# A gated MLP's second activation: the SiLU evaluation on ScalarE becomes a sigmoid on ScalarE and a multiplication on VectorE

## The diff under test

In layer 1 ScalarE evaluates a sigmoid where it evaluated SiLU. It writes the sigmoid to the tile `sg`, which layer 1 did not use, and a new VectorE instruction `silu(c)` multiplies it by the linear gate. `hidden(c)` and the release of the bank of the gate of quarter 21 in layer 1 wait for that product (`silu_done`). Layer 0 computes as before.

```diff
--- before.py
+++ after.py
@@ -229,6 +229,7 @@
         copied = sem("copied")
         summed = sem("summed")
         sig_done = sem("sig_done")
+        silu_done = sem("silu_done")
         h_done = sem("h_done")
         s_made = sem("s_made")
         part_added = sem("part_added")
@@ -253,6 +254,9 @@
 
         def n_hid(qq, w, c):
             return 8 * qq + 4 * w + HID[c] + 1
+
+        def n_silu(qq, w, c):
+            return n_hid(qq - QN // 2, w, c)
 
         def n_hop(qq, pr, c):
             return len(HOPS) * qq + HOPS.index((pr, c)) + 1
@@ -638,8 +642,10 @@
                                 pe.wait_ge(c21_done, 2 * pq + side + 1)
                             elif side == 1:
                                 pe.wait_ge(h_done, n_hid(pq, pw, 21))
+                            elif place(pq)[0] == 0:
+                                pe.wait_ge(sig_done, n_hid(pq, pw, 21))
                             else:
-                                pe.wait_ge(sig_done, n_hid(pq, pw, 21))
+                                pe.wait_ge(silu_done, n_silu(pq, pw, 21))
                         elif pr == 6:
                             pe.wait_ge(copied, n_copied(qq, w, 1, side))
                         elif pr == 7:
@@ -838,19 +844,26 @@
                                 act.wait_ge(part_added, n_part(pq, c, side))
                         nc.scalar.activation(dst, X(side), ACT.Copy).then_inc(copied, 1)
 
-                    def gated(c):
+                    def sigmoid(c):
 
                         if c == 21:
                             act.wait_ge(slot_done, n_slot(qq, w, 4, 0))
                         else:
                             act.wait_ge(summed, n_summed(qq, w, c, 0))
                         src = {11: p_buf[:, 0], 22: u3_buf[:, 0], 21: X(0), 12: u2_buf[:, 0]}[c]
-                        dst = c21_buf if c == 21 else src
-                        if c == 21 and g > 0 and pw < 2:
-                            act.wait_ge(h_done, n_hid(pq, pw, 21))
-                        elif c == 21 and g > 2:
-                            act.wait_ge(h_done, n_hid(pq, 1, 21))
-                        nc.scalar.activation(dst, src, (ACT.Sigmoid, ACT.Silu)[l]).then_inc(sig_done, 1)
+                        if l == 0:
+                            dst = c21_buf if c == 21 else src
+                            if c == 21 and g > 0 and pw < 2:
+                                act.wait_ge(h_done, n_hid(pq, pw, 21))
+                            elif c == 21 and g > 2:
+                                act.wait_ge(h_done, n_hid(pq, 1, 21))
+                        else:
+                            dst = sg[:, {11: 0, 22: 1, 21: 0, 12: 1}[c]]
+                            if c in (21, 12):
+                                act.wait_ge(silu_done, n_silu(qq, w, {21: 11, 12: 22}[c]))
+                            elif n_silu(qq, w, c) > 4:
+                                act.wait_ge(silu_done, n_silu(qq, w, 11) - 1)
+                        nc.scalar.activation(dst, src, ACT.Sigmoid).then_inc(sig_done, 1)
 
                     def copy_c21(side):
                         t, half = RES_AT[21]
@@ -920,7 +933,7 @@
                         if s == 7:
                             copy(7, 0)
                             if w < 2:
-                                gated(11)
+                                sigmoid(11)
                             if is_late(u + 1):
                                 unit_kv_qT(u + 1)
                             if w == 2 and prepares:
@@ -930,7 +943,7 @@
                         if s == 9:
                             copy(7, 1)
                             if w < 2:
-                                gated(22)
+                                sigmoid(22)
                             if is_late(u + 1):
                                 unit_sq(u + 1)
                             if w == 1 and prepares:
@@ -939,12 +952,12 @@
                                 split_x(nxt, 6)
                         if s == 10:
                             if w < 2:
-                                gated(21)
+                                sigmoid(21)
                                 hop_split(1, w)
                             elif p == 0:
                                 copy_c21(0)
                         if s == 11 and w < 2:
-                            gated(12)
+                            sigmoid(12)
                         if s == 12 and w == 2 and p == 0:
                             copy_c21(1)
                         if s == 13 and is_late(u):
@@ -1068,10 +1081,20 @@
                         nc.vector.tensor_tensor(res[:, t, half, side], X(side), res[:, t, half, side], ALU.add
                                                 ).then_inc(c21_done, 1)
 
+                    def silu(c):
+                        src = {11: p_buf[:, 0], 22: u3_buf[:, 0], 21: X(0), 12: u2_buf[:, 0]}[c]
+                        dst = c21_buf if c == 21 else src
+                        dve.wait_ge(sig_done, n_hid(qq, w, c))
+                        nc.vector.tensor_tensor(dst, src, sg[:, {11: 0, 22: 1, 21: 0, 12: 1}[c]], ALU.mult
+                                                ).then_inc(silu_done, 1)
+
                     def hidden(c):
                         gate = {11: p_buf[:, 0], 22: u3_buf[:, 0], 21: c21_buf, 12: u2_buf[:, 0]}[c]
                         val = {11: p_buf[:, 1], 22: u3_buf[:, 1], 21: X(1), 12: u2_buf[:, 1]}[c]
-                        dve.wait_ge(sig_done, n_hid(qq, w, c))
+                        if l == 0:
+                            dve.wait_ge(sig_done, n_hid(qq, w, c))
+                        else:
+                            dve.wait_ge(silu_done, n_silu(qq, w, c))
                         if c == 21:
                             dve.wait_ge(slot_done, n_slot(qq, w, 4, 1))
                         else:
@@ -1115,20 +1138,28 @@
                         total(11, 1)
                         if units:
                             total(22, 1)
+                        if l == 1:
+                            silu(11)
                         hidden(11)
                         if w == 1:
                             hop_split(6, 0)
                         if not units:
                             total(22, 1)
+                        if l == 1:
+                            silu(22)
                         hidden(22)
                         if is_late(u + 1):
                             unit_norm(u + 1)
                         if w == 1 and prepares:
                             split_x(nxt, 2)
+                        if l == 1:
+                            silu(21)
                         total(12, 0)
                         hidden(21)
                         hidden_s1(w)
                         total(12, 1)
+                        if l == 1:
+                            silu(12)
                         hidden(12)
                     else:
                         hop_split(1, 1)
```

## The program it belongs to

```python
def _attn_ref(q, k, v, g_norm):          # q, k, v: (8, 8, 576, 64)
    kv = np.einsum('bhsd,bhse->bhde', k, v)
    out = np.einsum('bhsd,bhde->bhse', q, kv)
    rms = np.sqrt(np.mean(out * out, axis=-1, keepdims=True) + 1e-06)
    return (out / rms * g_norm).astype(np.float32)

def _moe_ref(x, w_gate, w_val, w_out):   # x: (4608, 512), w: 512x1536, 512x1536, 1536x512
    gate = 1.0 / (1.0 + np.exp(-(x @ w_gate)))
    val = x @ w_val
    return (gate * val @ w_out).astype(np.float32)

def _moe2_ref(x, w_gate, w_val, w_out):
    g = x @ w_gate
    silu = g * (1.0 / (1.0 + np.exp(-g)))
    val = x @ w_val
    return (silu * val @ w_out).astype(np.float32)

# result: _moe2_ref(_moe_ref(attention output as 4608 x 512, ...), ...)
```

## Where the time went without the edit

| what | value |
|---|---|
| median of 3 runs | 1859.66 us (1858.72 to 1862.0) |
| profiled execution: own time / span | 1862.0 us / 1860.2 us |
| PE busy in the span | 1768.1 us (95%) |
| VectorE (DVE) busy | 1227.8 us (66%) |
| ScalarE (ACT) busy | 893.4 us (48%) |
| GpSimd (POOL) busy | 465.2 us (25%) |
| mean granted TensorE clock | 0.986 |

### One profiled run, no edit

How to read it: one execution, slowest core, us unless ns; L and a number is a source line. 1 busy time by engine, 2 the same in 40 slices (tenths; PEclk the granted TensorE clock), 3 DMA queues, 4 the chain that set the end, 5 groups by cost and what they waited for, 6 DMA issues and landing times.

```text
span 1860.2 us, 30746 instructions
## 1 busy us (share of the span) xinstructions
PE 1768.1 (95%) x11184; PEld 1723.4 (93%) x11184; DVE 1227.8 (66%) x1849; ACT 893.4 (48%) x1677; POOL 465.2 (25%) x374
## 2 busy tenths in 40 slices
PE   6898999999999999999998899999999999999997
PEld 5797898899999999999997899998999999999997
DVE  3566767777766668656668777777756668755554
ACT  3555555554544445444444544544544445544444
POOL 5623323313311125111135211113311124211111
PEclk9999999999999999999999899999999999999999
DMA  8777587556665566665655444447655566554452
GB/s 204 211 229 233 170 272 225 178 185 230 219 207 191 187 216 216 220 208 203 207 181 198 166 176 174 174 177 242 218 201 205 187 209 201 190 184 182 179 184 82
DMA packets 201558, 368.49 MB, mean 198 GB/s; under 512 B 49856, under 2 KB 161472, under 8 KB 201408
## 3 DMA queue, kind: packets, MB, share of 16 engines
q1 hardware_dynamic: 201408, 366.53, 58.9%
HBM read 234.36 MB, written 130.55 MB: 196 GB/s over the span
## 4 chain that ended last, share of the span: by engine, by line
PE 62%; issue 14%; DVE 7%; DMA 7%; POOL 6%; SPq 2%; ACT 1%; POOLq 0%; DVEq 0%; ACTq 0%
PE ps L681 59%; POOL arena L1261 2%; DMA wops<-in_v_dram 2%; DVE arena L1062 1%; DVE hop L1023 1%; DVE xo L971 1%; DMA wops<-in_moe_w_gate_dram 1%; DMA arena<-x 1%; PE ps L591 1%; DVE arena L1080 1%; PE ps L624 1%; DMA x<-wops 1%; POOL wops L1187 1%; POOL wops L1184 1%; POOL rrms L1179 1%
## 5 line engine op out<-in xcount | busy, mean ns | idle before, releaser
L681 PE MATMUL ps<-xo,wa 128*128 128x384 f32 x6048 | 1088.6, 338 | 14.1 <-ACT arena L839 12.8
L681 PEld LDWEIGHTS ps<-xo,wa 128*128 128x128 f32 x6048 | 1054.0, 189 | 19.2 <-ACT arena L839 15.7
L839 ACT ACTIVATE arena<-ps 128x384 f32<-128x384 f32 x648 | 317.6, 491 | 605.8 <-PE ps L681 594.4
L1062 DVE TENSOR_TENSOR arena<-ps,arena 128x384 f32<-128x384 f32 x648 | 351.7, 553 | 383.6 <-PE ps L681 295.7
L681 PE MATMUL ps<-hop,wb 128*128 128x384 f32 x3024 | 557.3, 341 | 37.6 <-DVE arena L1080 17.1
L681 PEld LDWEIGHTS ps<-hop,wb 128*128 128x128 f32 x3024 | 533.4, 191 | 51.2 <-DVE arena L1080 17.1
L1023 DVE TENSOR_TENSOR hop<-arena,hop 128x384 fp32r<-128x384 f32 (+1 forms) x396 | 306.0, 795 | 45.8 <-ACT hop L821 40.3
L1261 POOL TENSOR_TENSOR arena<-arena 128x384 f32<-128x384 f32 x144 | 144.1, 1024 | 751.5 <-DVE arena L1062 751.5
L821 ACT ACTIVATE hop<-arena 128x384 fp32r<-128x384 f32 (+1 forms) x396 | 233.2, 608 | 77.5 <-DVE arena L1080 38.5
L1080 DVE TENSOR_TENSOR arena<-arena 128x384 f32<-128x384 f32 x216 | 143.1, 664 | 19.7 <-DVE arena L1062 0.5
L853 ACT ACTIVATE arena<-arena 128x384 f32<-128x384 f32 x216 | 112.5, 521 | 83.8 <-DVE arena L1062 83.7
(11 more groups left out here) (60 smaller groups left out, 885.9 us busy)
## 6 DMA issues: line engine op xcount, KB each, us to landing
xo<-x_operands SPq DMA_DIRECT2D x168, 768.0 KB, 6.5
x_operands<-xo SPq DMA_DIRECT2D x84, 768.0 KB, 4.5
x<-arena SPq DMA_DIRECT2D x120, 384.0 KB, 3.4
arena<-x SPq DMA_DIRECT2D x96, 384.0 KB, 4.3
xraw<-x SPq DMA_DIRECT2D x22, 768.0 KB, 6.7
out_dram<-wops SPq DMA_DIRECT2D x48, 192.0 KB, 2.1
wops<-in_k_dram SPq DMA_DIRECT2D x22, 288.0 KB, 4.6
wops<-in_v_dram SPq DMA_DIRECT2D x22, 288.0 KB, 5.1
```

Of the source, the lines that this page charges most:

```text
L681: mm = pe.matmul(dst, lhsT, rhs, start=(pr in (1, 5, 2) and c == 0 and i == 0), stop=(c == 1 and i == 2), skip_group_check=(pr in (6, 7, 4 ...
L839: nc.scalar.activation(dst, X(side), ACT.Copy).then_inc(copied, 1)
L1062: nc.vector.tensor_tensor(dst, acc, buf, ALU.add).then_inc(summed, 1)
```

## Timing with the edit

New time over old: 1.0157, so slower.

| kernel | median | lowest to highest |
|---|---|---|
| before | 1860.65 us | 1858.72 to 1862.0 (4 runs) |
| after | 1890.66 us | 1886.0 to 1891.87 (4 runs) |

The ratio is 1.0157, with a 95% interval of 1.0137 to 1.0177: slower by 30 us, which is under 2% but clear of the spread of both kernels. The profiled execution of the kernel after has a span of 1886.1 us and took 1887.9 us, so the two traces differ by 25.9 us.

What follows compares the result with a forecast made beforehand. The prediction took TensorE, busy for 95% of the span, to set the pace. It summed 1860 + 18 (first pass) + 6 (waits) + 3 (slower matmuls) - 1 (table load) = 1886 us, with a range of 1871 to 1905 us.

Steps and rivals of the forecast that it cites:

- the added VectorE work costs only what lies ahead of a turn at which TensorE waits: Turn from window 1 to window 2: only additions to VectorE's chain ahead cost; most of about 80 us runs under matmuls.
- the first pass pays about 3 us a block, 18 us in six blocks: Layer 1, first pass: window 1's four multiplications come on top, 2.2 us, about 3 us with GpSimd's stretching; 18 us in all.
- the other 12 blocks pay 0.5 us of wait each: Layer 1 outside its first pass: VectorE's small gaps do not absorb everything; 0.5 us of wait per block, 6 us.
- the last hidden product starts 1.4 us later: Window 2 of the other 12 blocks: the last product, which started at 1417.65 us, moves by about 1.4 us.
- The room of under 1 us that I had given the operand splits behind it: Behind the last product in the 12 blocks: operand splits, above all the one at 1421.48 us, had under 1 us of room.
- new waits bring slower matmuls behind them, 3 us in the 12 blocks: Blocks outside layer 1's first pass: matmuls run slower for a while after a wait; 3 us taken.
- the removed table load and the activation's own time hardly matter: ScalarE in layer 1: one table load of 1.28 us goes, entered as -1 us; the activation stays as long.

## Afterwards

### Why the prediction was right in sum and partly wrong in its terms

**Outcome and main cause.** The kernel became slower by 30 us, from 1860.65 to 1890.66 us (ratio 1.0157, interval 1.0137 to 1.0177); the forecast was 1886 us with a range of 1871 to 1905 us. Layer 1 has 18 blocks, numbers 18 to 35, in three passes of six. The main cause is the VectorE time of the new multiplications in 12 of its 36 windows 0 and 1, those in which VectorE also splits weights or the next block's input: they stand in its queue ahead of the instruction that TensorE waits for. With the multiplications at full width in those 12 windows alone, and at 8 of 384 columns elsewhere, the kernel was still 1.49% slower; with full ones in the other 24 alone, 0.17%; with all at 8 columns, 0.45%.

**That the added VectorE work costs only what lies ahead of a turn at which TensorE waits: right, but there are two such turns.** The multiplications added 70 us of VectorE busy time in all, and nine blocks of the 18 (25 to 28 and 31 to 35) kept their length within 0.01 us. I had looked only at the turn from window 1 to window 2. In blocks 24 and 30 TensorE now also waits 1.86 us at the turn from window 0 to window 1, where it had not waited: VectorE's product frees the PSUM bank there, which ScalarE's activation freed before. In block 24 that wait and the slower window behind it (16.37 us instead of 14.72) are 3.5 of the 5.4 us added.

**That the first pass pays about 3 us a block, 18 us in six blocks: right in mechanism, too large in sum.** Blocks 19 to 22 gained 9.8 us, 1.5 to 3.0 us each, and the two at the ends 1.8 and 1.5 us: 13.1 us. I added the price of four multiplications on top, and expected some to be stretched; but only three of the four stand ahead of the instruction that TensorE waits for. In the trace one of them met a GpSimd instruction and took 1.77 us, and so pushed the hidden product and the split beside the next two GpSimd instructions. TensorE's wait grew from about 2.3 to 4.2 us in these blocks. With GpSimd's input sums cut to 8 columns the same change cost 0.7 us in such a block, and 16.8 us in the whole kernel. So in these blocks most of the price is GpSimd's company. Blocks 23, 24, 29 and 30, with weight splits, paid no less in that run (2.5, 5.3, 3.0 and 3.8 us), but GpSimd's sums of the weights still ran beside VectorE there. With one 128x768 split moved behind the chain, TensorE's wait fell from 4.24 to 1.81 us and the kernel took 1875.07 us: what stands in VectorE's queue ahead of the turn sets the wait.

The Trainium skill, "SBUF — State Buffer", section "SBUF: two separate sides", says that VectorE instructions with two SBUF inputs and GpSimd instructions that read SBUF exclude each other for the whole instruction, on a port pair they share. The traces agree: 8 columns took 0.155 us alone and 1.70 us beside a GpSimd sum, ending 0.04 us behind it, while instructions with one input in PSUM ran at 0.54 us beside such a sum.

**That the other 12 blocks pay 0.5 us of wait each: the step that failed.** Those 12 are two kinds, and neither behaved so. Nine paid nothing. I had counted that the last hidden product starts 1.4 us later; it starts 0.7 us later, as more idle time of VectorE took up the added work. The room of under 1 us that I had given the operand splits behind it was about right: VectorE's idle time ahead of the last of them had been 0.73 us, and took up the rest. The instruction behind that split starts 5.33 us behind the start of window 2, where it was 5.25 us. The other three (24, 29 and 30), at the turn of the passes, paid 5.4, 3.0 and 3.6 us, 11.9 us in all. There VectorE carries weight splits of 2.0 us each among the sums, GpSimd's weight sums stretch some multiplications to about 1 us, and TensorE waits at a second turn. I had read a quiet block of the middle of a pass and taken it for all twelve; block 29 had had a wait of 1.60 us inside window 2 even before the change.

**That the total came out so near is in part luck.** The first pass got 5 us too much. The 12 others got 6 us for waits and 3 us for slower matmuls, and paid 11.9 us, 3 us too little, in three blocks instead of twelve. The two errors largely cancel.

**That new waits bring slower matmuls behind them, 3 us in the 12 blocks: right in kind, too small.** In blocks 24, 29 and 30 TensorE's waits grew by 7.3 us and the blocks by 11.9 us, so 4.6 us is matmuls that ran slower or overlapped less with the window ahead. In blocks 19 to 22, for which I had added nothing, waits grew by 7.8 us and the blocks by 9.8 us, 2.0 us more. In one of them window 2 took 17.68 us, where a window behind no wait takes 14.72 and the same one took 16.8 us before the change. The granted clock of the kernel after behind one such wait (stretch, its length, then busy time of the engines; PEclk is the third number from the end) shows why:

```profile
1092.40:1095.00 2.60, 2.60 (x8) 2.50 (x9) 2.53 (x6) 1.05 (x2) 0.00 (x0) 0.50 0.74 302
1095.00:1098.00 3.00, 3.00 (x11) 3.00 (x11) 2.80 (x6) 0.53 (x1) 0.00 (x0) 0.50 0.00 0
1098.00:1101.00 3.00, 3.00 (x18) 3.00 (x17) 1.03 (x2) 1.97 (x5) 0.00 (x0) 0.95 0.00 0
1101.00:1104.00 3.00, 3.00 (x19) 3.00 (x18) 2.75 (x5) 2.48 (x6) 0.00 (x0) 1.00 0.00 0
```

TensorE had waited 4.20 us, and was then granted half its clock, 1.2 GHz, for some 5.6 us, and full 2.4 GHz again behind it. The Trainium skill, "TensorE: Matmul & The Clock Gate", section "What's actually happening", lists these two states of the clock, and the rows of 0.50 and of 1.00 agree.

**That the removed table load and the activation's own time hardly matter: right as far as the rows go.** One load of 1.28 us went away, and an activation on SBUF takes 0.52 us with either function. No run took the load out alone.

**What stays open.** How much of the price in the blocks with weight splits is the added VectorE work by itself and how much is GpSimd's weight sums beside it was not tested. With the multiplications cut to 8 columns everywhere the kernel was 0.45% slower than before; its trace is 2.2 us longer in layer 1, with 3.4 us in blocks 24, 29 and 30, and 2.7 us longer ahead of it, in code that is the same. How much of the 3.4 us is the new hand-over of the bank and how much the short instructions beside GpSimd was not separated. With the full multiplications in the 24 less crowded windows it was only 0.17%, though that is more work, so differences of 0.3% between such kernels are not explained here. The tail behind the last block is 1.8 us longer after the change, and why is not known.

### What to carry to other kernels

Before moving work to an engine with idle time on average, look at each kind of block by itself, the first and last ones of a pass too, and ask at every turn what that engine does just ahead of the instruction that the bottleneck waits for. Idle time in the steady blocks hid the added work fully here; a block where the bottleneck already waited for that engine paid for what was added ahead of the wait, and a bit more for the clock behind it. If the work must go there, move what nobody waits for soon behind the chain: one such move brought the kernel from 1.57% to 0.86% above the kernel before, about 13 of the 30 us.

### What the runs showed of the hardware

- A VectorE instruction with both inputs in SBUF that starts while a GpSimd instruction with its inputs in SBUF runs does not end before that one, at any size seen: 128x8 elements took 1.70 us against 0.155 us alone and ended 0.04 us after it; 128x384 elements took 2.06 us against 0.56 us and ended 0.41 us after it. With an input in PSUM, 128x384 elements took 0.54 us beside GpSimd, as they do alone.
- It depends on which starts first: in the kernel with 8 columns a hidden product that started 0.01 us ahead of a GpSimd sum took its usual 0.56 us, and in the kernel after a weight split that started 0.73 us ahead of one took its usual 2.02 us.
- A wait of TensorE of about 1.9 us is followed by slower matmuls in some places and not in others: behind 1.86 us, 84 matmuls took 16.37 us in block 24 (mean granted clock 0.73 in the first 3 us) and 14.80 us in block 30 of the same execution (1.00).
- GpSimd's three sums per block beside VectorE had cost the kernel before about 21 us (1839.97 us with the sums cut to 8 columns, ratio 0.9888): blocks 19 to 22 took 43.7 us instead of 48.0 us.
